# Low parts on VectorE behind the first gates, and the second group's x on SyncE's queue

**Trace summary.** The page is one execution under the profiler, slowest core; times in us unless marked ns, Lnnn a source line. Parts: engine busy times, 40 slices in busy tenths (PEclk is TensorE's granted clock), DMA queues, the critical chain, the costliest instruction groups (busy, mean ns, idle before and its releaser), DMA issues.

```text
span 1129.7 us, 28105 instructions
## 1 busy us (share of the span) xinstructions
PE 1120.0 (99%) x9738; PEld 1104.4 (98%) x9738; DVE 790.3 (70%) x1278; ACT 875.1 (77%) x1652; POOL 811.4 (72%) x577
## 2 busy tenths in 40 slices
PE   9999999999999999999999999999999999999998
PEld 7789999999999999999999999999999999999997
DVE  7877667777677776677776777766777766777665
ACT  5888777877778777777777787777778777877775
POOL 6788787676886767877678876778767688676600
PEclk9999999999999999999999999999999999999999
DMA  9523334322334323344223343233442233332111
GB/s 198 102 53 62 57 70 79 79 56 38 69 74 79 65 50 54 67 79 79 56 42 65 74 79 67 53 51 65 79 79 57 44 61 74 79 75 50 25 44 33
DMA packets 289753, 75.26 MB, mean 67 GB/s; under 512 B 266368, under 2 KB 271104, under 8 KB 289728
## 3 DMA queue, kind: packets, MB, share of 16 engines
q1 hardware_dynamic: 280656, 73.76, 33.3%
q10 hardware_dynamic: 9072, 1.18, 0.9%
HBM read 24.69 MB, written 12.58 MB: 33 GB/s over the span
## 4 chain that ended last, share of the span: by engine, by line
PE 94%; DVE 2%; POOL 2%; DMA 1%; ACT 1%; ACTq 0%; issue 0%; DVEq 0%
PE slot L1090 44%; PE acc_main L1118 29%; PE acc_rest L1129 20%; POOL taps_all L502 1%; DMA x_in<-in_x 1%; DVE gate_low L864 1%; ACT gate_high L741 0%; DVE slot L858 0%; ACTq L312 0%; POOL main_low L639 0%; DVE conv L893 0%; DMA gen_in<-in_weight_gen 0%; ACTq L305 0%; POOL side_low L639 0%; PE acc_rest L1139 0%
## 5 line engine op out<-in xcount | busy, mean ns | idle before, releaser
L1090 PE MATMUL slot<-xt,main_high 64*128 64x512 f32 x2008 | 695.8, 386 | 0.6 <-DVE gate_low L864 0.6
L1118 PE MATMUL acc_main<-gate_high,out_w_main 64*128 64x512 f32 x2024 | 620.8, 386 | 2.0 <-DVE gate_low L864 2.0
L864 DVE TENSOR_TENSOR gate_low<-slot,gate_high 128x512 fp32r<-128x512 f32 x506 | 350.0, 692 | 323.2 <-ACT gate_high L741 317.9
L730 ACT ACTIVATE squares<-slot 128x512 f32<-128x512 f32 x506 | 301.7, 596 | 193.5 <-PE slot L1090 193.0
L1129 PE MATMUL acc_rest<-gate_low,out_w_side 64*128 64x512 f32 x1012 | 390.8, 386 | 0.0
L1118 PE MATMUL acc_main<-gate_low,out_w_main 64*128 64x512 f32 x1012 | 390.7, 386 | 0.0
L1129 PE MATMUL acc_rest<-gate_high,out_w_side 64*128 64x512 f32 x1012 | 390.7, 386 | 0.0
L1090 PE MATMUL slot<-xt,main_low 64*128 64x512 f32 x1004 | 388.0, 386 | 0.0
L1090 PE MATMUL slot<-xt,side_high 64*128 64x512 f32 x1004 | 387.6, 386 | 0.0
L1118 PEld LDWEIGHTS acc_main<-gate_high,out_w_main 64*128 64x128 f32 x2024 | 372.0, 184 | 4.5 <-DVE gate_low L864 3.3
L1090 PEld LDWEIGHTS slot<-xt,main_high 64*128 64x128 f32 x2008 | 369.5, 184 | 3.3 <-DVE gate_low L864 1.4
(11 more groups left out here) (131 smaller groups left out, 707.7 us busy)
## 6 DMA issues: line engine op xcount, KB each, us to landing
xt<-xt SPq DMA_DIRECT2D x128, 128.0 KB, 2.9
xt<-rest_turn SPq DMA_DIRECT2D x128, 128.0 KB, 3.0
x_in<-in_x SPq DMA_DIRECT2D x118, 132.0 KB, 3.0
out<-taps_all SPq DMA_DIRECT2D x189, 64.0 KB, 1.8
taps_all<-taps_all SPq DMA_DIRECT2D x31, 128.0 KB, 2.2
gen_in<-in_weight_gen SPq DMA_DIRECT2D x122, 28.0 KB, 2.0
out_raw<-in_moe_w_out SPq DMA_DIRECT2D x4, 384.0 KB, 6.2
x_in<-in_x ACTq DMA_DIRECT2D x6, 132.0 KB, 7.9
```

The costliest lines, as they stand in the source:

```text
L730: nc.scalar.activation(half_relu[n % 2], tile_slot(pair, b, n)[:], ACT.Relu, scale=0.5, bias=0.5).then_inc(relu_done, 1)
L864: nc.vector.tensor_tensor(gate_low[n % GATES][:], tile_slot(pair, b, n)[:], gate_high[n % GATES][:].bitcast(F32), ALU.subtract).then_inc(g ...
L1090: ins = nc.tensor.matmul(tile_slot(pair, b, n)[:], weights(part, kind, n, rows), xt_part[b][rows, :], start=(j == 0), stop=(j == UNITS - 1))
L1118: ins = nc.tensor.matmul(acc_main[b][:], out_w_main[rows, n, 1 if j == 1 else 0, :], gate[rows, :], start=(turn == 0 and i == 0), stop=(tu ...
```

**Starting point.**

| | before |
|---|---|
| median of 3 runs (lowest to highest) | 1132.11 us (1131.68 to 1132.59) |
| profiled execution: time, span | 1131.48 us, 1129.7 us |
| TensorE matmul busy | 1120.0 us (99%) |
| VectorE busy | 790.3 us (70%) |
| ScalarE busy | 875.1 us (77%) |
| GpSimd busy | 811.4 us (72%) |
| granted TensorE clock | 1.00 |

**Task.**

```python
w = exp(weight_gen - max(weight_gen))            # over the 7 taps
w = w / (sum(w) + 1e-9)
x_unf = x_pad[:, idx, :]                         # 7 steps of each sequence, zeros ahead of it
attn = einsum('bshk,bskhg->bshg', w, x_unf)      # x: (4, 4096, 192), 8 heads of 24
h = attn.reshape(16384, 192) @ w_in              # w_in: (192, 2048)
g = where(h >= 1, h, where(h <= -1, 0, (h + 1) ** 2 / 4))
out = g @ w_out                                  # w_out: (2048, 192)
```

**Patch.** Input pieces 2, 3 and 4 get their low parts on VectorE, after gates 0, 1 and 2, with a semaphore of their own; GpSimd makes the first four tap products without a break. VectorE's second half of the first output low moves ahead of gate 0. The second group's x is issued by SyncE ahead of output chunk 0 and the later rows, no longer by ScalarE. The second group's sums each come one tile sooner, and so do the turns and high parts of its x.

```diff
--- before.py
+++ after.py
@@ -26,15 +26,15 @@
                8: ("in", 7), 10: ("out", 3)}
 
 
-FIRST_OUT_LOWS_AFTER = {0: 1}
-SECOND_SUMS_AFTER = {3: ((0, 0),), 4: ((0, 1),), 5: ((0, 2),), 6: ((0, 3),), 7: ((1, 0), (1, 1)), 8: ((1, 2), (1, 3))}
+FIRST_IN_LOWS_AFTER = {0: 2, 1: 3, 2: 4}
+SECOND_SUMS_AFTER = {2: ((0, 0),), 3: ((0, 1),), 4: ((0, 2),), 5: ((0, 3),), 6: ((1, 0), (1, 1)), 7: ((1, 2), (1, 3))}
 EARLY_TAPS = 4
 
 WARM_PRODUCTS = (16, 4)
 W_CHUNKS = 4
 LAG = 3
-FIRST_MAIN_AFTER, FIRST_REST_AFTER = (8, 9), (10, 10)
-FIRST_REST_HIGH_AFTER, FIRST_TURNED_HIGH_AFTER = (9, 9), (9, 10)
+FIRST_MAIN_AFTER, FIRST_REST_AFTER = (7, 9), (9, 10)
+FIRST_REST_HIGH_AFTER, FIRST_TURNED_HIGH_AFTER = (8, 9), (8, 10)
 OUT_TURNS_AT = (6, 7)
 MAX_AT, MAIN_AT, SUM_AT, REST_AT = 1, 7, 8, 9
 WHOLE_TILES = 6
@@ -162,6 +162,7 @@
         ident_done = sem("ident_done")
         in_high_done = sem("in_high_done")
         in_low_done = sem("in_low_done")
+        first_in_low_done = sem("first_in_low_done")
         out_high_done = sem("out_high_done")
         first_out_low_done = sem("first_out_low_done")
         out_low_done = sem("out_low_done")
@@ -417,6 +418,8 @@
                 load_whole(sp, q)
             for q in range(QUADS):
                 load_mix(sp, q)
+            for q in range(QUADS):
+                load_x(sp, 0, 1, q)
             load_out(0)
             for part in range(2):
                 for q in range(QUADS):
@@ -550,11 +553,7 @@
 
             pool.wait_ge(x_loaded[1], 16 * QUADS)
             pool.wait_ge(taps_ready, 2)
-            taps(0, 2)
-            in_low_part(pool, nc.gpsimd, 2).then_inc(in_low_done, 1)
-            in_low_part(pool, nc.gpsimd, 3).then_inc(in_low_done, 1)
-            taps(2, EARLY_TAPS)
-            in_low_part(pool, nc.gpsimd, 4).then_inc(in_low_done, 1)
+            taps(0, EARLY_TAPS)
             in_low_part(pool, nc.gpsimd, 5).then_inc(in_low_done, 1)
             out_low(pool, nc.gpsimd, 1).then_inc(out_low_done, 1)
             taps(EARLY_TAPS, K)
@@ -767,8 +766,6 @@
             exponent(0, 0)
             for q in range(QUADS):
                 load_gen(act, 0, 1, q)
-            for q in range(QUADS):
-                load_x(act, 0, 1, q)
 
             def in_high_part(piece):
                 (raw, high, low), loaded, count = IN_PIECES[piece]
@@ -974,8 +971,8 @@
                                         ).then_inc(first_out_low_done, 1)
 
             def first_work(b, n):
-                if b == 0 and n in FIRST_OUT_LOWS_AFTER:
-                    first_out_low(FIRST_OUT_LOWS_AFTER[n])
+                if b == 0 and n in FIRST_IN_LOWS_AFTER:
+                    in_low_part(dve, nc.vector, FIRST_IN_LOWS_AFTER[n]).then_inc(first_in_low_done, 1)
                 for late, piece in SECOND_SUMS_AFTER.get(n, ()) if b == 0 else ():
                     second_sum(late, piece)
                 for step in FIRST_SOFTMAX_AFTER[b].get(n, ()):
@@ -1012,7 +1009,8 @@
                         else:
                             next_work(pair, b, n)
 
-            first_out_low(0)
+            for piece in range(2):
+                first_out_low(piece)
             over_pairs(dve, body)
             gate_rest(PAIRS - 1, 1, NT - 1)
             dve.wait_ge(upper_copied, 1)
@@ -1081,11 +1079,18 @@
                     wait(pe, side_high_copied[side], pair, 32, 16 * (b + 1))
                 if begins and j == 8:
                     wait(pe, side_low_copied[side], pair, 32, 16 * (b + 1))
-                if first and n in (WHOLE_TILES, WHOLE_TILES + 4) and j in (0, 1, 6, 7):
-                    pe.wait_ge(in_low_done if j % 2 else in_high_done,
-                               (3 if n == WHOLE_TILES else 5) + j // 6)
-                if is_second(pair, b) and n == 0 and j in (3, 4, 6, 7):
-                    pe.wait_ge(in_low_done if j in (4, 7) else in_high_done, 7 + j // 6)
+                if first and n in (WHOLE_TILES, WHOLE_TILES + 4) and j in (0, 6):
+                    pe.wait_ge(in_high_done, (3 if n == WHOLE_TILES else 5) + j // 6)
+                if first and n == WHOLE_TILES and j in (1, 7):
+                    pe.wait_ge(first_in_low_done, 1 + j // 6)
+                if first and n == WHOLE_TILES + 4 and j == 1:
+                    pe.wait_ge(first_in_low_done, 3)
+                if first and n == WHOLE_TILES + 4 and j == 7:
+                    pe.wait_ge(in_low_done, 3)
+                if is_second(pair, b) and n == 0 and j in (3, 6):
+                    pe.wait_ge(in_high_done, 7 + j // 6)
+                if is_second(pair, b) and n == 0 and j in (4, 7):
+                    pe.wait_ge(in_low_done, 4 + j // 6)
                 part, kind, xt_part = products[j]
                 ins = nc.tensor.matmul(tile_slot(pair, b, n)[:], weights(part, kind, n, rows), xt_part[b][rows, :],
                                        start=(j == 0), stop=(j == UNITS - 1))
```

**Forecast.** TensorE, busy 99% of the span, was the bound, so only holes in the first pair of groups counted: +1.3 us from gates, less 0.1 to 0.3 of small waits, about +1.1, giving 1133.2 us, between 1131.0 and 1135.0.

**After the run.** The edit hardly moved the run time (+0.34%).

| | before | after |
|---|---|---|
| median of 7 runs (lowest to highest) | 1131.88 us (1131.68 to 1132.59) | 1135.84 us (1135.25 to 1136.70) |
| profiled execution: time, span | 1131.48, 1129.7 us | 1135.84, 1134.0 us |
| mean granted TensorE clock | 1.00 | 0.996 |

The ratio is 1.0034, 95% interval 1.0025 to 1.0043: 3.96 us slower, outside the predicted range. Whatever was lost was lost early: between 200 and 400 us both kernels run 1768 matmuls.

The account below looks back on a forecast made before the run.

Parts of the forecast that it names:

- the order of events near 40 us: VectorE reaches the late sums near 33.3 us, waits about 2.4 us for GpSimd's products; TensorE stands longer near 38 to 42.
- the next hole: TensorE's hole following the one near 38 to 42 us, forecast to be lost together with the short waits for copied x.
- the delay of the gates: VectorE's gates in the first pair of groups: about 1.3 us behind, gate_low 8 near 43.4 against 42.07 us.
- mostly into idle time: On VectorE: the three added lows were to fit mostly into its idle time; no separate size given.
- ScalarE's high of output chunk 1: GpSimd's low of this chunk needs it; forecast to end about 29.2 us, against 28.4 before, by the new gate order.
- the 1.04 us hole at 62.77 us: TensorE's wait for gate_low before 62.77 us, where fewer slots are left; forecast to follow the gates again.

Follow-up runs that it names:

- run 1768: Not a run's label: "run" is a verb here; between 200 and 400 us the kernels before and after both execute 1768 matmuls.

**Why the prediction was wrong, and what the measured loss is made of.**

The forecast was 1133.2 us, about 1.1 us slower and within 0.2%. Measured were 1135.84 against 1131.88 us, 3.96 us slower. Below, gate n and gate_low n are VectorE's two steps for hidden tile n of the first group, a hole is a stretch in which TensorE loads no weights, the late sums are VectorE's sums of the second group's last three tap products, and x is the second group's input.

**The main cause is that the late sums stand ahead of gate 7.** VectorE works in order. When it reaches the late sums it waits 2.28 us for GpSimd's last products, with one gate fewer done than before, and TensorE then waits 3.11 us for gate_low 7. With the late sums and the turns and high parts of x that follow them put back one tile, all the rest of the change kept, the kernel took 1132.62 us, 0.75 us over before (ratio 1.0007, 0.9997 to 1.0017), and the granted clock stayed up in all ten runs. So 3.2 of the 3.96 us are this placement, directly and through the clock. The turns were not put back apart from the sums; that the sums carry most of it is read from the wait of 2.28 us, against 0.71 us for the turn on VectorE.

**Right: the order of events near 40 us.** The prediction had VectorE wait about 2.4 us behind gate 6 (measured 2.28), the gates fall behind, TensorE stand longer near 38 to 42 us, and the next hole vanish. But this chain started about 1.4 us later than forecast: the late sums at 37.22 us (forecast 35.8), gate_low 7 at 42.84 (41.4), gate_low 8 at 44.77 (43.4). That the wait of 2.28 us fits is partly luck, as VectorE arrived 1.6 us late (34.94 instead of 33.3) and the products ended 1.4 us late.

**Wrong: the delay of the gates was taken as 1.3 us, with the added lows fitting "mostly into idle time".** Measured were 2.7 us on gate_low 8. This step took the lows at the lengths seen before the change. The second half of the first output low took 1.77 us, and input piece 2 took 1.43 us, because GpSimd's products were running: with x left on ScalarE's queue, so that these products began after it, the first of the two took 0.42 us. The Trainium skill says in "SBUF — State Buffer", section "Who interferes with whom", that a VectorE instruction with two inputs in SBUF contends with a GpSimd instruction that reads SBUF, while a `tensor_reduce` does not. The traces agree: these lows stretch, and the sums take 0.94 to 0.95 us with products beside them or not. With the two lows replaced by writes of zeros, which read nothing, the kernel took 1134.52 us, 1.3 us less.

Gate 0 was late by 1.0 us, and ScalarE's high of output chunk 1, forecast to end at about 29.2 us, ended at 30.59 us behind late gates. GpSimd's last products start behind that high, and so the late sums start late. The lows are not its only limit: with the two replaced it still ended at 30.02 us. SyncE issued output chunk 1 at 24.82 us instead of 21.05 us, behind x, and in five of the six traced kernels with x on SyncE's queue this high waited 0.26 to 1.45 us for the chunk.

**Missing: the clock.** The prediction carried no term for it and gave no reason. The 1.62 us hole before the change left the granted clock at 1.00. After the change there are two holes, 1.68 and 3.11 us with only 0.8 us of weight loads between them, and towards the end of the second the clock fell to 0.50, 1.2 instead of 2.4 GHz, until about 50 us. That matmuls then start every 0.43 us and no longer every 0.23 us is a loss of about 2.8 us in 6.1 us (6.1 x (1 - 0.227/0.425)), but most of it falls where TensorE would have waited for the late gates anyway, as it did before. It is probably also why the 1.04 us hole at 62.77 us, which the prediction had follow the gates, is gone: with the clock up and the late sums put back it is there (1.13 us at 64.18). No run separates this from the late gates. With ten products of zeros in the second hole, which kept the clock in nine of ten runs, the kernel took 1134.81 us: the clock is worth about 1.2 us in the end time. The tenth run of that kernel, with the clock fallen, took 1.4 us longer than the median of the nine. In "TensorE: Matmul & The Clock Gate", section "What's actually happening", the Trainium skill says that the clock is gated by how busy the engine has recently been. The traces agree as far as they go: in the changed kernel it fell inside the longest hole and rose again under steady work, and in the tenth run it fell between 42 and 43 us, behind a hole of 1.78 us that ended at 40.54, while TensorE was already at work.

**Small: x on SyncE's queue, and the lows alone.** Moving x alone changed nothing (1132.16 against 1132.08 us). GpSimd began 0.5 us sooner, but the transfers behind x came later: output chunk 1 was issued at 25.36 us instead of 21.05, and ScalarE waited 1.45 us for it. The lows alone also changed nothing by their median (1132.19 us), though in their profiled execution, 0.5 us above that median, input pieces 2 and 4 took 2.03 and 2.29 us beside GpSimd's products and gate_low 8 came 1.2 us late. Together, with the late sums in their old place, they cost 0.7 to 0.75 us by the medians; that interval still includes zero. Why the two together should cost more than each alone is not shown.

In sum, by the medians: 3.2 us go with the place of the late sums, 1.2 us of them through the clock, and 0.75 us stay with the lows and x. The gates of the profiled executions seem to split the 2.7 us otherwise: gate_low 8 starts 1.3 us sooner with the late sums put back (43.50 against 44.77) and is still 1.4 us later than before (42.07). But single executions differ by nearly as much. The two behind the 1.4 us are 1.4 us apart in time too (1132.88 and 1131.48 us), where the medians are 0.75 us apart; and between two executions in which ScalarE waited equally for output chunk 1, the place of the late sums is worth 2.1 us on gate_low 8 (45.62 with the added zeros, 43.50 put back). Taking two lows away from the changed kernel also gave back 1.3 us. The share of the lows and x is thus 0.75 to 1.4 us by these figures, and is not settled more closely. Nor do the shares simply add up: the clock also fell in one of ten runs with the lows alone moved (mean 0.997, 1133.83 us), so the place of the sums made its fall regular, but is not the only thing that can bring it down.

**What to carry to other kernels.**

When work that depends on a slow helper engine is moved ahead of a gate in an in-order engine, compare when the data is ready with when the engine gets there: if it would wait longer than before, the move costs the consumers of the gate, however early the result itself may be. Size an instruction that moves to VectorE by a row in which GpSimd runs beside it. And price a lengthened TensorE hole twice, as a wait and as a possible fall of the granted clock behind it.

**What was not expected of the hardware.**

- The same 128x256 subtraction of two SBUF tensors took 0.42 us with GpSimd idle and 1.77 us with a GpSimd product begun just ahead of it. GpSimd's four products took 7.19 us beside VectorE's lows and 6.56 us with two of them replaced by writes of zeros.
- After two holes of 1.68 and 3.11 us in quick succession the granted clock stood at half for about 7 us, and its mean was 0.996 to 0.998 in all seven runs. In one of ten runs with the second hole filled by work it fell all the same, and so it did in one of ten with only the lows moved.
- Single executions of two kernels with nearly the same work up to 40 us differed by 0.85 us in when VectorE reached the late sums, with the load of one weight chunk landing later or sooner.
- Four x loads took 3.91 us to issue on SyncE's queue at the start, and the same four later on 2.16 us; everything behind them in that queue, the copies of the turned x too, was issued 3.8 us later (19.75 instead of 15.99 us).
